# Reordered start-up of a fused attention and mixture kernel: issue queues, gate work and weight transfers

## The diff under test

Chunk 0's queries, keys and values are issued by ScalarE instead of SyncE. SyncE issues the gates of chunks 2 to 5, which ScalarE issued before, and the router's weights (phi) and dp after the first expert's weights. Chunk 2's queries and keys are issued in half-step 1 ahead of `four_high`, which goes behind that half-step's numerators; those of chunks 3 to 5 are issued ahead of the numerators. ScalarE builds only half of its constant rows before the first gates, two constant copies go to VectorE, and an activation on one column of a cleared tile comes first on ScalarE. On VectorE the gate steps of chunk 1 go behind the first weighted scores, the running maxima of chunks 2 and 3 ahead of them, the rest of `four_chunks` to half-step 1. w2 comes in two transfers instead of one, w1's last third in one instead of two. TensorE's warm-up has 8 matmuls instead of 16.

```diff
@@ -324,10 +324,10 @@
             return ring2[:, place(n)[0]] if place(n)[0] < RING else late2[n - RING]
 
         def w1_landed(eng, n):
-            eng.wait_ge(w1_in[place(n)[0]], 48 * place(n)[1])
+            eng.wait_ge(w1_in[place(n)[0]], 32 * place(n)[1])
 
         def w2_landed(eng, n):
-            eng.wait_ge(w2_in[place(n)[0]], 16 * place(n)[1])
+            eng.wait_ge(w2_in[place(n)[0]], 32 * place(n)[1])
 
         def w1_split(e, fb):
             return (w1x_hi, w1x_lo) if (e, fb) == (0, 1) else (w1_hi, w1_lo)
@@ -388,29 +388,37 @@
                 w1 = w1a[n] if n < E1 else w1b[n - E1]
                 sp.dma_start(w1_of(n)[:, 0:2, :], w1[0:2 * P].rearrange("(p k) f -> p k f", k=2))\
                     .then_inc(w1_in[place(n)[0]], 16)
-                for fb in range(2):
-                    sp.dma_start(w1_half(n, fb, 2), w1[2 * P:DM, 512 * fb:512 * fb + 512])\
-                        .then_inc(w1_in[place(n)[0]], 16)
+
+                sp.dma_start(w1_third(n), w1[2 * P:DM].rearrange("p (b f) -> b p f", b=2))\
+                    .then_inc(w1_in[place(n)[0]], 16)
 
             def load_w2(n):
                 w2 = w2a[n] if n < E1 else w2b[n - E1]
                 if n < E1:
 
-                    dst = w2_of(n)[:].rearrange("p (b t) d -> p b (t d)", b=2)
-                    sp.dma_start(dst, w2.rearrange("(b p t) d -> p b (t d)", b=2, t=4)).then_inc(w2_in[place(n)[0]], 16)
+                    for b in range(2):
+                        sp.dma_start(w2_of(n)[:, 4 * b:4 * b + 4].rearrange("p t d -> p (t d)"),
+                                     w2[512 * b:512 * b + 512].rearrange("(p t) d -> p (t d)", t=4))\
+                            .then_inc(w2_in[place(n)[0]], 16)
                 else:
-                    sp.dma_start(w2_of(n)[:], w2.rearrange("(t p) d -> p t d", p=P)).then_inc(w2_in[place(n)[0]], 16)
-
-            for c in range(2):
-                load_qk(sp, c)
-                load_nat(sp, c)
-            sp.wait_ge(phi_zero, 1)
-            for k, (k0, kn) in enumerate(KS):
-                sp.dma_start(phi_s[P - kn:P, k, :], phi[k0:k0 + kn]).then_inc(phi_in, 16)
-            sp.dma_start(p_n[:], dp).then_inc(dp_in, 16)
+                    for b in range(2):
+                        sp.dma_start(w2_of(n)[:, 4 * b:4 * b + 4],
+                                     w2[512 * b:512 * b + 512].rearrange("(t p) d -> p t d", p=P))\
+                            .then_inc(w2_in[place(n)[0]], 16)
+
+            sp.wait_ge(zero4, 2)
+            for c in range(2, NC):
+                sp.dma_start(fi4[group(c)], gates[:, :, part[c]]).then_inc(gates4_in, 16)
+            load_qk(sp, 1)
+            load_nat(sp, 1)
             for n in range(RING):
                 load_w1(n)
                 load_w2(n)
+                if n == 0:
+                    sp.wait_ge(phi_zero, 1)
+                    for k, (k0, kn) in enumerate(KS):
+                        sp.dma_start(phi_s[P - kn:P, k, :], phi[k0:k0 + kn]).then_inc(phi_in, 16)
+                    sp.dma_start(p_n[:], dp).then_inc(dp_in, 16)
 
 
             sp.wait_ge(sc_ready, NH - 2)
@@ -577,23 +585,25 @@
                 act.wait_ge(u4_lo_ready, 2)
                 act.activation(l_a[96:112, c % 2], u4_lo[group(c)], ACT.Copy).then_inc(l_placed, 1)
 
+            load_qk(act, 0)
+            load_nat(act, 0)
+
             act.wait_ge(zero4, 2)
-            for c in range(2, NC):
-                act.dma_start(fi4[group(c)], gates[:, :, part[c]]).then_inc(gates4_in, 16)
+            act.activation(u4_hi[:, 0, 0:1], parity4[:, 0:1], ACT.Copy)
             act.wait_ge(const_in, 16)
-            act.activation(l_a[0:64], const_s[0:64, 2 * P + 8:2 * P + 10].unsqueeze(1).unsqueeze(3)
-                           .to_broadcast([64, 2, 2, P]), ACT.Copy).then_inc(parity_ready, 1)
-            act.activation(r_a[64:112], own[0:48].unsqueeze(2).to_broadcast([48, 8, P]), ACT.Copy)\
-                .then_inc(own_ready, 1)
-            act.activation(ident_r[:], ident, ACT.Copy).then_inc(mask_ready, 1)
-            act.wait_ge(mask_made, 2)
-            act.activation(mask_r[:], mask_f[:], ACT.Copy).then_inc(mask_ready, 1)
+
+            def constant_rows(n):
+
+                act.activation(l_a[0:64, n], const_s[0:64, 2 * P + 8:2 * P + 10].unsqueeze(2)
+                               .to_broadcast([64, 2, P]), ACT.Copy).then_inc(parity_ready, 1)
+                act.activation(r_a[64:112, 4 * n:4 * n + 4], own[0:48, 4 * n:4 * n + 4].unsqueeze(2)
+                               .to_broadcast([48, 4, P]), ACT.Copy).then_inc(own_ready, 1)
+
+            constant_rows(0)
             gates_high(0)
             rounded_inputs(0)
             inputs_high(0)
-            act.activation(marks[0:48], const_s[0:48, 2 * P + 10:CONST], ACT.Copy).then_inc(marks_ready, 1)
-            for c in range(2, NC):
-                act.activation(parity4[group(c)], const_s[0:16, 2 * P + 8:2 * P + 10], ACT.Copy).then_inc(parity4_ready, 1)
+            constant_rows(1)
 
             def exponentials(h):
                 for a in range(2):
@@ -656,11 +666,15 @@
                     if h >= 2:
                         decays(h)
                 if h == 0:
+                    act.activation(marks[0:48], const_s[0:48, 2 * P + 10:CONST], ACT.Copy).then_inc(marks_ready, 1)
                     gates_high(1)
                     rounded_inputs(1)
+                    for c in range(2, NC):
+                        act.activation(parity4[group(c)], const_s[0:16, 2 * P + 8:2 * P + 10], ACT.Copy)\
+                            .then_inc(parity4_ready, 1)
                 if h == 1:
                     inputs_high(1)
-                    four_high()
+                    load_qk(act, 2)
                 if h == 2:
                     place_gates(2)
                 if h % 2 == 1 and 3 <= (h + 3) // 2 < NC:
@@ -671,7 +685,11 @@
                     output_gates(h - 1)
                     if h == 8:
                         slot_exps(0)
+                    if h >= 3 and h % 2 == 1 and (h + 3) // 2 < NC:
+                        load_qk(act, (h + 3) // 2)
                     numerators(h - 1)
+                if h == 1:
+                    four_high()
                 if h == NH + 2:
                     slot_inputs(0)
                 if h >= 3:
@@ -679,8 +697,6 @@
                 if h == NH:
                     slot_exps(1)
                     slot_weights(1, bank[0][:, 0:P])
-                if h % 2 == 1 and (h + 3) // 2 < NC:
-                    load_qk(act, (h + 3) // 2)
                 if h % 2 == 0 and 2 <= (h + 2) // 2 < NC:
                     load_nat(act, (h + 2) // 2)
 
@@ -842,14 +858,16 @@
                                              in1=u_r[:, a], op0=ALU.mult, op1=ALU.subtract)\
                         .then_inc(u_placed, 1)
 
-            def four_chunks():
+            def four_max(chunks):
                 dve.wait_ge(gates4_in, 16 * (NC - 2))
-                for c in range(2, NC):
+                for c in chunks:
 
                     last = max_of(1)[:, P - 1:P] if c == 2 else m4[group(c - 1), P:P + 1]
                     link(dve.tensor_copy(m4[group(c), 0:1], last))
                     link(dve.tensor_tensor_scan(m4[group(c), 1:P + 1], fi4[group(c), 0], fi4[group(c), 1],
                                                 m4[group(c), 0:1], ALU.add, ALU.max))
+
+            def four_chunks():
                 f, i = fi4[:, 0], fi4[:, 1]
                 link(dve.tensor_tensor(f, f, m4[:, 0:P], ALU.add))
                 link(dve.tensor_tensor(f, f, m4[:, 1:P + 1], ALU.subtract))
@@ -872,13 +890,14 @@
             gate_steps(0)
             gate_sums(0)
             input_sums(0)
+            dve.wait_ge(const_in, 16)
+            dve.tensor_copy(ident_r[:], ident).then_inc(mask_ready, 1)
             gates_low(0)
+            dve.wait_ge(mask_made, 2)
+            dve.tensor_copy(mask_r[:], mask_f[:]).then_inc(mask_ready, 1)
             inputs_low(0)
             running_max(1)
-            forget_gates(1)
-            gate_steps(1)
-            gate_sums(1)
-            input_sums(1)
+            four_max((2, 3))
 
             def own_slots():
                 dve.wait_ge(const_in, 16)
@@ -942,6 +961,10 @@
                 if h < NH:
                     weighted_scores(h)
                 if h == 0:
+                    forget_gates(1)
+                    gate_steps(1)
+                    gate_sums(1)
+                    input_sums(1)
                     gates_low(1)
                 if 1 <= h <= NHS:
                     new_state(h - 1)
@@ -950,8 +973,9 @@
 
                 if h == 0:
                     inputs_low(1)
+                if h == 1:
+                    four_max((4, 5))
                     four_chunks()
-                if h == 1:
                     four_low()
                 if h == 9:
                     domain_weights()
@@ -1088,19 +1112,20 @@
                     k = slice(P * (i % 3), P * (i % 3) + P)
```

(7 more changed lines are left out.)

## The computation

```python
for t in range(S):                                    # attention, C: [B, H, 40, 40]
    m_new = max(f_gate[t] + m, i_gate[t])
    f, i = exp(f_gate[t] + m - m_new), exp(i_gate[t] - m_new)
    C = f * C + i * outer(v[t], k[t]);  n = f * n + i * k[t];  m = m_new
    y[t] = sigmoid(o_gate[t]) * (C @ q[t]) / max(abs(n @ q[t]), 1)
logits = x @ phi                                      # x: [1536, 320], 32 slots
slot_input = softmax(logits, over rows).T @ x
slot_out[e] = relu(slot_input[e] @ w1[e]) @ w2[e]     # 8 experts, 320 -> 1024 -> 320
x = softmax(logits, over slots) @ slot_out
out = sum_e p[:, e] * (relu(x @ w1b[e]) @ w2b[e])     # 4 experts
```

## The kernel as it stood

| | |
|---|---|
| time, median of 2 | 335.29 us (332.75 to 337.84) |
| profiled execution | 335.11 us, span 333.5 us |
| TensorE matmul busy | 316.7 us, 95% of the span |
| VectorE, ScalarE, GpSimd busy | 170.5, 147.0, 88.6 us |
| share of the ending chain | PE 80%, DMA 7%, DVE 6%, ACT 2% |
| first exponents on TensorE | 9.88 us |
| scores of half-steps 0, 1, 2, 3 begin | 11.02, 15.02, 22.08, 26.14 us |
| TensorE's longest wait for qk_s (weight load of the scores) | 2.8 us |
| VectorE, gates of chunks 2 to 5 up to u4 | 15.43 to 20.73 us |
| values (nat_s) issued by ScalarE: median from issue to landing | 11.6 us |
| DMA moved, first 110 us | 31.00 MB, 282 GB/s |

### Its profile

How to read it: one execution, slowest core, us unless ns; L and a number is a source line. 1 busy time by engine, 2 the same in 40 slices (tenths; PEclk the granted TensorE clock), 3 DMA queues, 4 the chain that set the end, 5 groups by cost and what they waited for, 6 DMA issues and landing times.

```text
span 333.5 us, 7171 instructions
## 1 busy us (share of the span) xinstructions
PE 316.7 (95%) x2912; PEld 282.0 (85%) x2912; DVE 170.5 (51%) x346; ACT 147.0 (44%) x298; POOL 88.6 (27%) x109
## 2 busy tenths in 40 slices
PE   4988999899899989999999999999999999999996
PEld 4876777777685647999999999999999999999995
DVE  5987356774535436453535354545353545453533
ACT  4657366654422356444344354344245345222231
POOL 4627346442000022043134033134033234100000
PEclk9999699999999999999999999999999999999999
DMA  6999999996887999900000000000000000001102
GB/s 162 321 308 283 291 351 252 335 276 238 304 289 241 343 333 335 319 15 0 2 0 2 1 3 0 0 2 0 2 0 2 0 0 3 0 34 46 58 22 79
DMA packets 14103, 43.79 MB, mean 131 GB/s; under 512 B 1784, under 2 KB 7704, under 8 KB 12056
## 3 DMA queue, kind: packets, MB, share of 16 engines
q1 hardware_dynamic: 12904, 37.02, 35.2%
q10 hardware_dynamic: 1168, 6.33, 6.2%
HBM read 41.37 MB, written 1.97 MB: 130 GB/s over the span
## 4 chain that ended last, share of the span: by engine, by line
PE 80%; DMA 7%; DVE 6%; ACT 2%; issue 2%; ACTq 1%; DVEq 0%
PE psum L1393 17%; PE psum L1394 17%; PE psum L1395 17%; DMA qk_s<-in_qk_t 7%; PE psum L1375 7%; PE psum L1319 3%; PE psum L1156 2%; PE psum L1148 2%; PE psum L1122 2%; PE psum L1301 1%; PE psum L1177 1%; PE psum L1089 1%; DVE m L851 1%; DVE l_a L840 1%; PE psum L1347 1%
## 5 line engine op out<-in xcount | busy, mean ns | idle before, releaser
L1393 PE MATMUL psum<-w_hi,h_hi 128*128 128x320 f32 x384 | 120.0, 313 | 0.3 <-DVE h_lo L1067 0.3
L1067 DVE SCALAR_TENSOR_TENSOR h_lo<-psum,h_hi 128x512 fp32r<-128x512 f32 x96 | 66.3, 691 | 102.8 <-ACT h_hi L760 102.8
L1394 PE MATMUL psum<-w_lo,h_hi 128*128 128x320 f32 x384 | 118.8, 309 | 0.0
L1395 PE MATMUL psum<-w_hi,h_lo 128*128 128x320 f32 x384 | 118.6, 309 | 0.0
L760 ACT ACTIVATE h_hi<-psum 128x512 fp32r<-128x512 f32 x96 | 57.4, 598 | 113.7 <-PE psum L1375 113.7
L1393 PEld LDWEIGHTS psum<-w_hi,h_hi 128*128 128x128 f32 x384 | 72.1, 188 | 3.5 <-DVE h_lo L1067 3.0
L1394 PEld LDWEIGHTS psum<-w_lo,h_hi 128*128 128x128 f32 x384 | 72.1, 188 | 3.4
L1395 PEld LDWEIGHTS psum<-w_hi,h_lo 128*128 128x128 f32 x384 | 72.4, 189 | 0.0
L1375 PE MATMUL psum<-c_t,g_mix 128*128 128x512 f32 x96 | 37.7, 395 | 0.4 <-DVE g_mix L1027 0.4
L524 POOL TENSOR_TENSOR w_lo<-ring,w_hi 128x320 fp32r<-128x320 f32 x24 | 21.3, 886 | 50.3 <-ACT w_hi L733 50.3
L518 POOL TENSOR_TENSOR w_lo<-ring,w_hi 128x512 fp32r<-128x512 f32 x12 | 15.4, 1305 | 61.7 <-ACT w_hi L707 61.7
(11 more groups left out here) (194 smaller groups left out, 372.0 us busy)
## 6 DMA issues: line engine op xcount, KB each, us to landing
ring<-in_w2a SPq DMA_DIRECT2D x6, 1280.0 KB, 33.3
ring<-in_w1a SPq DMA_DIRECT2D x6, 1024.0 KB, 20.4
ring<-in_w2b SPq DMA_DIRECT2D x4, 1280.0 KB, 14.9
ring<-in_w1b SPq DMA_DIRECT2D x4, 1024.0 KB, 13.5
nat_s<-in_nat ACTq DMA_DIRECT2D x3, 968.0 KB, 11.6
qk_s<-in_qk_t ACTq DMA_DIRECT2D x8, 320.0 KB
nat_s<-in_nat SPq DMA_DIRECT2D x2, 968.0 KB, 11.3
out<-acc SPq DMA_DIRECT2D x12, 160.0 KB, 1.9
```

Source lines behind the costliest of these rows:

```text
L1067: dve.scalar_tensor_tensor(out=h_lo[:, i % HB], in0=bank[i % 2][:], scalar=0.0, in1=h_hi[:, i % HB], op0=ALU.max, op1=ALU.subtract)\
L1393: pe.matmul(o, hi, w2_hi[:, f, :], start=(f == 0), stop=False)
L1394: pe.matmul(o, hi, w2_lo[:, f, :], start=False, stop=False)
L1395: ins = pe.matmul(o, lo, w2_hi[:, f, :], start=False, stop=(f == FT - 1))
```

## Measured

Run time went up by 10.4%.

The changed kernel takes 368.85 us (365.69 to 370.44, median of 11) against 335.71 us (median of 10) measured with it: ratio 1.1039, 95% interval 1.0984 to 1.1094. It is 10% slower; 328.0 us, a gain, was forecast. Executions of these kernels differ by some us, mostly where TensorE's granted clock falls to its lower level for a stretch of the attention; the ratios leave the slow ones out, and of the experiment with the reordered weights, whose profiled execution took 346.2 us, only transfer rows are read.

What follows compares the result with a forecast made beforehand. TensorE was taken to pace the attention, at about 5.5 us a step, and to stay busy in the second mixture. Gains of 6.0 + 1.5 - 0.5, about 7 us, gave 328.0 us, range 323.5 to 333.5.

Steps and rivals of the forecast that it cites:

- Splitting w2 and joining w1's third move the same bytes: 0.: Expert weight loads: two transfers for w2 and one for w1's last third were to change the time by 0.
- Later stages shift along with the attention.: Stages behind the attention: they were to move along with it, with no gain or loss of their own.
- 6.0 us from chunk 2: Attention, chunk 2: earlier queries and keys were to remove 2.8 us of TensorE idling and 3.2 us of slowed clock.
- 1.5 us from the start of the attention: Attention's head: first exponents 1.5 to 2 us sooner on ScalarE, of which 1 to 1.5 us was to survive.
- The way to slower that was named: Attention: earlier requests collide with weight transfers, values come late, TensorE's clock falls again, about 338 us; slower by over 2%: 0.05.

Runs made afterwards that it cites:

- the experiment with the reordered weights: Changed kernel, w1's last third still one transfer, but the host stores its rows' two halves one behind the other (128 rows of 512): 333.72 us, ratio 0.9986.

## Review

### Why the prediction was wrong

The change costs 33 us because w1's last third, joined into one transfer, is read as 2 blocks by 64 rows, and such a transfer runs on two of the sixteen DMA engines. It is shown from four sides. The join alone, put into the old kernel, makes it 369.11 us (one execution). Undone in the new kernel it gives 335.88 instead of 368.85. With w2 in one transfer again and the join kept the kernel still takes 364.97 (one execution); there the attention ended 15 us later than in the changed kernel, and yet the last expert's weights came at the same moment (151.59 and 151.66 us), so the weight stream sets the time. And the same bytes in one transfer of 128 rows take 333.72. While a joined third runs, the trace shows 52 GB/s and a DMA share of 0.13, against 324 GB/s and 0.98 before. The Trainium skill, page "DMA: Bandwidth & Descriptors", section "Why a DMA increments its semaphore by 16 and not by 1", says that a copy uses the largest number of engines up to 16 that divides the slowest dimension of both patterns; here that is 2, and the trace agrees with its 0.13 (2 of 16).

- **"Splitting w2 and joining w1's third move the same bytes: 0."** This step failed, and it is the one that made the outcome. Bytes were counted, not how the source pattern spreads them. 262 KB at 52 to 57 GB/s is about 5 us, during which the other fourteen engines have next to nothing; an expert then takes 12.2 us instead of an estimated 8.1 (2.62 MB at 324 GB/s). For splitting w2 the 0 stands to within some us: 364.97 us with w2 in one (one execution), beside 365.69 to 370.44 with it in two, both with the third joined.
- **Later stages shift along with the attention.** This failed for the same reason. The experts wait for their weights: TensorE stood 29.1 us (14.9 + 7.7 + 6.5) for w1 and w2 behind the attention, its clock at 0.61 between 107 and 119 us, and the last expert's second layer began at 151.66 us instead of 123.04. The dense mixture began 32.1 us later, at 162.95 us instead of 130.82.
- **6.0 us from chunk 2, its queries issued 4 to 6 us sooner.** The size came, but not in the way that was foreseen. In the changed kernel it is 11.08 us (39.20 minus 28.12) from the scores of half-step 3 to those of half-step 5 instead of 16.59 (42.73 minus 26.14), 5.5 us less, and with w1's last third in two transfers again 11.09. But the queries were issued only 3.1 us sooner in the one (17.69 against 20.78) and at 20.78 us, no sooner than before, in the other. There TensorE reached half-step 3 5.1 us later (31.20 against 26.14), which fits that the queries were no longer waited for. A wait of 1.44 us for the next queries follows in half-step 6, the last scores begin at 78.27 us (78.14 before), and the kernel is as fast as before (1.0054, 0.9992 to 1.0115).
- **1.5 us from the start of the attention.** The sign was wrong, and this loss eats what chunk 2 gives: half-step 3 begins at 28.12 us in the changed kernel and at 31.20 with the third in two, instead of 26.14. Moving chunk 0 to a second queue was taken as free, but its 1.6 MB run on the same DMA engines beside the constants, which TensorE gets at 6.85 and 6.39 us instead of 4.22. With chunk 0 back on the first queue the constants came at 4.26 us, which shows this cause of their delay, but the start was not won back: the queries were late, the clock low (0.59) for 8 us, and half-step 3 began at 30.23 us. With the third in two alone another 2.7 us went in half-step 0, whose score matmuls took 2.08 us instead of 1.16. The halved warm-up may be behind that, but no run tried it by itself, and the changed kernel, with the same warm-up, took 1.16.
- **The 4.8 us by which the changed kernel's last scores come sooner (73.34 against 78.14)** do not need the reordering: the join alone, in the old order, brings them to 72.56 us. A throttled weight stream leaves the DMA engines to the attention's loads. With the stream at full rate and chunk 0 back on the first queue the reordering itself brought them to 75.64 us, but the experts behind took 1.5 us longer, for a cause that stays open, and the time of 334.82 us cannot be told from that of the kernel before (0.9975, 0.9922 to 1.0029).
- **The way to slower that was named**, values arriving late and the clock falling in the attention, at 338 us, is not what made the kernel slower: the attention became faster, the experts starved.

### What to carry to other kernels

Before two transfers are joined, look at the outermost dimension of both patterns: if the join puts a 2 in front, it can run on two DMA engines, however many rows follow; store the data so that the rows lead. When the chain blames the issue of a transfer, look at what stands ahead of it in the queue, and put windows on the dips of the rate: a DMA share that is a small multiple of 1/16 while work is queued is the sign. A load moved to another queue still shares the DMA engines with the loads beside it: look which small transfer it delays, and before a vanished wait is counted as a gain, look whether the engine only came to it later.

### What the runs showed of the hardware that was not expected

A short transfer on two engines (262 KB, about 5 us at 52 to 57 GB/s) starves the fourteen others: the mean rate was 215 GB/s instead of 324. SyncE's next issue was held meanwhile (10.8 us in the row of w2), which fits that nothing behind it in the queue could run ahead; with w2 in one transfer its issue was still held for 7.9 to 10.6 us an expert and the rate stayed at 223 GB/s. And 1.6 MB on ScalarE's queue delayed 197 KB of constants that SyncE had issued 0.2 us before it from 4.26 to 6.39 us: two queues do not give a small transfer the right of way.
